# Two more theta tiles ahead of the branch between attention and the first MLP

### What is the reference?

```python
scores = scale * np.matmul(q, k.transpose(0, 1, 3, 2))       # 2 x 8 heads, 768 x 64
keep = (pos[None, :] < n_sink) | ((rel >= 0) & (rel < window))  # n_sink 4, window 128
a = softmax(np.where(keep, scores, -1e9));  x = a @ v         # x: 2 x 768 x 512
theta = x @ w_theta                                           # 512 x 512
y = einsum('ts,bsd->btd', w_tok_r, x * cos(theta)) + einsum('ts,bsd->btd', w_tok_i, x * sin(theta))
u = x + y;  x = u + np.maximum(u @ w_ch, 0.0)
h = np.maximum(x @ w_in, 0.0);  u, v = h[..., :512], h[..., 512:]
v_s = einsum('ts,bsd->btd', w_spatial, layernorm(v)) + b_spatial[None, :, None]
out = (u * v_s) @ w_out
```

### Which lines change?

Sets 4 and 5 of `xth` and `xtl` get places of their own, for tiles 2 and 3; theta tiles take other banks; each engine reads the flag `general` ahead of the last pair rather than at the branch; the last V product goes ahead of theta tile 0; theta tiles 2 and 3 are made ahead of the branch.

```diff
+        split_0 = z_at + GT * DM * 4
+        early = (split_0 + 6144, split_0 + 12288, split_0 + 12288 + 8 * K_COLS, v_d_at)
+        xth += [at(f"xth{4 + j}", early[2 * j], [P, KC, P], F32R) for j in range(2)]
+        xtl += [at(f"xtl{4 + j}", early[2 * j + 1], [P, KC, P], F32R) for j in range(2)]
...
-            return banks[(0, 2, 3, 1, 2, 3)[t // 2]][:, t % 2, :]
+            return banks[(0, 1, 2, 0, 3, 2)[t // 2]][:, t % 2, :]
+        def x_set(t):
+            return 2 + t if t in (2, 3) else (0, 0, 0, 2, 0, 2)[t // 2] + t % 2
...
# ScalarE
+            act.wait_ge(s_general, 2)
+            by_general = act.value_load(general[0:1, 0:1])
             pair(PAIRS - 1, 0, False, False)
             pair(PAIRS - 1, 1, False, True)
             copy_o(2 * PAIRS - 1, 1)
-            act.wait_ge(s_xt, 2 * 2 * PAIRS)
             for t in range(2, 4):
                 x_high(t)
-            act.wait_ge(s_general, 2)
-            with act.If(act.value_load(general[0:1, 0:1]) > 0):
+            act.wait_ge(s_xt, 2 * 2 * PAIRS)
+            with act.If(by_general > 0):
...
# VectorE
+            dve.wait_ge(s_general, 2)
+            by_general = dve.value_load(general[0:1, 0:1])
             pair(PAIRS - 1, 0, False, False)
             pair(PAIRS - 1, 1, False, True)
             weights(2 * PAIRS - 1, 1)
+            for t in range(2, 4):
+                x_low(t)
             normalise(2 * PAIRS - 1, PAIRS - 1, 1, 1)
             copy_x(2 * PAIRS - 1, PAIRS - 1, 1, 1)
-            for t in range(2, 4):
-                x_low(t)
-            with dve.If(dve.value_load(general[0:1, 0:1]) > 0):
+            with dve.If(by_general > 0):
...
# TensorE
+            pe.wait_ge(s_general, 2)
+            by_general = pe.value_load(general[0:1, 0:1])
             pair(PAIRS - 1, 0, False, False)
             pair(PAIRS - 1, 1, False, True)
+            times_v(2 * PAIRS * TILES - 1, TILES - 1, 2 * PAIRS - 1, PAIRS - 1, 1)
             pe.wait_ge(s_th_w, 2)
             pe.wait_ge(s_exp, 2 * (2 * PAIRS * TILES - 1))
             theta(0)
-            times_v(2 * PAIRS * TILES - 1, TILES - 1, 2 * PAIRS - 1, PAIRS - 1, 1)
+            turn_o(2 * PAIRS - 1, 1)
             theta(1)
-            turn_o(2 * PAIRS - 1, 1)
             turn_x(2 * PAIRS - 1, PAIRS - 1, 1, 1)
-            pe.wait_ge(s_general, 2)
-            with pe.If(pe.value_load(general[0:1, 0:1]) > 0):
+            pe.wait_ge(s_exp, 2 * 2 * PAIRS * TILES)
+            for t in range(2, 4):
+                theta(t)
+            with pe.If(by_general > 0):
...
-            for t in range(2, GT):
-                if t >= 4 * 2:
+            for t in range(4, GT):
+                if t // 2 in (3, 5):
                     pe.wait_ge(s_theta_used[t % 2], t // 2 - 2)
                 theta(t)
```

More of the change, by code:

```diff
@@ L118, in attn_moe_gmlp @@
         p_d = [at(f"p_d{b}", o + 3072 + 1024 * b, [P, 2, P], F32) for b in range(2)]
-        v_d = [at(f"v_d{b}", o + 5120 + 2560 * b, [P, TILES - 1, P], F32) for b in range(2)]
+        v_d_at = o + 5120
+        v_d = [at(f"v_d{b}", v_d_at + 2560 * b, [P, TILES - 1, P], F32) for b in range(2)]
         o += 10240
@@ L533, in x_high @@
             def x_high(t):
-                act.activation(xth[t % 4][:, :, :], x_t[:, :, t * P:(t + 1) * P], ACT.Copy).then_inc(s_xth[t % 2], 1)
+                act.activation(xth[x_set(t)][:, :, :], x_t[:, :, t * P:(t + 1) * P], ACT.Copy).then_inc(s_xth[t % 2], 1)
             def copy_pt(m, i):
@@ L608, in _ @@
                 for j in range(4):
-                    act.activation(xth[j][:, :, :], x_t[:, :, j * P:(j + 1) * P], ACT.Copy).then_inc(s_g_xth, 1)
+                    act.activation(xth[x_set(j)][:, :, :], x_t[:, :, j * P:(j + 1) * P], ACT.Copy).then_inc(s_g_xth, 1)
                 act.wait_ge(s_g_theta, 1)
@@ L817, in x_low @@
                 dve.wait_ge(s_xth[t % 2], t // 2 + 1)
-                dve.tensor_tensor(xtl[t % 4][:, :, :], x_t[:, :, t * P:(t + 1) * P], xth[t % 4][:, :, :].bitcast(F32),
+                dve.tensor_tensor(xtl[x_set(t)][:, :, :], x_t[:, :, t * P:(t + 1) * P], xth[x_set(t)][:, :, :].bitcast(F32),
                                   ALU.subtract).then_inc(s_xtl[t % 2], 1)
@@ L888, in _ @@
                 for b in range(2):
-                    dve.wait_ge(s_theta[b], 1)
+                    dve.wait_ge(s_theta[b], 2)
                 dve.tensor_scalar(g_sink[:, :], g_rel[:, :], g_rel[:, 0:1], lims[:, 0:1], ALU.subtract,
@@ L937, in _ @@
                     dve.wait_ge(s_g_xth, j + 1)
-                    dve.tensor_tensor(xtl[j][:, :, :], x_t[:, :, j * P:(j + 1) * P], xth[j][:, :, :].bitcast(F32),
+                    dve.tensor_tensor(xtl[x_set(j)][:, :, :], x_t[:, :, j * P:(j + 1) * P], xth[x_set(j)][:, :, :].bitcast(F32),
                                       ALU.subtract).then_inc(s_g_xtl, 1)
@@ L1157, in x_times_theta @@
                 for c in range(KC):
-                    mm = product(theta_ps(t), xth[t % 4][:, c, :], xtl[t % 4][:, c, :], th_hi[:, c, :],
+                    mm = product(theta_ps(t), xth[x_set(t)][:, c, :], xtl[x_set(t)][:, c, :], th_hi[:, c, :],
                                  th_lo[:, c, :], c == 0, c == KC - 1)
@@ L1241, in _ @@
                 pe.wait_ge(s_g_xtl, 4)
-                for j in range(2):
+                for j in range(4):
                     mm = x_times_theta(j)
```

### What did one profiled run look like?

The page is one execution under the profiler, slowest core; times in us unless marked ns, Lnnn a source line. Parts: engine busy times, 40 slices in busy tenths (PEclk is TensorE's granted clock), DMA queues, the critical chain, the costliest instruction groups (busy, mean ns, idle before and its releaser), DMA issues.

```text
span 454.5 us, 7202 instructions
## 1 busy us (share of the span) xinstructions
PE 431.5 (95%) x2712; PEld 368.7 (81%) x2712; DVE 227.4 (50%) x470; ACT 168.3 (37%) x420; POOL 189.4 (42%) x130
## 2 busy tenths in 40 slices
PE   0999999999978999999999999999999999999997
PEld 0676777777656889999999997887887889999885
DVE  5557887777636997233322646516415303333222
ACT  2436656656623983233323104325213211111221
POOL 3399987892000038886664400000000174442442
PEclk9999999999997999999999999999999999999999
DMA  3743545421000002003100023000002000000222
GB/s 117 278 149 124 203 147 163 150 84 43 1 2 5 1 3 91 0 1 134 52 2 0 1 99 143 1 0 1 0 0 93 0 0 1 0 0 0 93 93 92
DMA packets 9443, 26.94 MB, mean 59 GB/s; under 512 B 1216, under 2 KB 2240, under 8 KB 9408
## 3 DMA queue, kind: packets, MB, share of 16 engines
q1 hardware_dynamic: 7776, 21.24, 13.3%
q0 software_dynamic: 1344, 5.24, 3.2%
q10 hardware_dynamic: 288, 0.00, 0.0%
HBM read 23.33 MB, written 3.15 MB: 58 GB/s over the span
## 4 chain that ended last, share of the span: by engine, by line
PE 85%; POOL 6%; DVE 3%; DMA 2%; ACT 2%; issue 1%; ACTq 0%; SPq 0%; DVEq 0%; POOLq 0%
PE ps L1082 23%; PE ps L1084 22%; PE ps L1083 22%; PE ps L1139 6%; PE ps L1100 5%; PE ps L1118 2%; PE ps L1152 1%; PE ps L1146 1%; DMA lims_i<-in_window 1%; DMA k_raw<-in_k_t 1%; POOL th_lo L454 1%; POOL k_lo L428 1%; POOL q_lo L430 1%; PE ps L1120 1%; DVE x2l L1003 0%
## 5 line engine op out<-in xcount | busy, mean ns | idle before, releaser
L1082 PE MATMUL ps<-tok_hi,zl 128*128 128x384 f32 x192 | 64.2, 335 | 0.2 <-POOL zl L471 0.2
L1083 PE MATMUL ps<-tok_lo,zh 128*128 128x384 f32 x192 | 64.1, 334 | 0.0
L1084 PE MATMUL ps<-tok_hi,zh 128*128 128x384 f32 x192 | 64.1, 334 | 0.0
L529 ACT ACTIVATE probs<-ps,neg_max 128x160 f32<-128x160 f32 (+1 forms) x96 | 37.1, 399 | 44.7 <-DVE neg_max L806 44.5
L471 POOL TENSOR_TENSOR zl<-cos_sb,zh 128x768 fp32r<-128x768 f32 x8 | 18.9, 2368 | 64.2 <-ACT zh L637 64.2
L977 DVE TENSOR_TENSOR x_t<-ps,x_t 128x768 f32<-128x768 f32 x16 | 15.3, 957 | 58.9 <-PE ps L1084 58.8
L503 POOL DMA_DIRECT2D wo_raw<-in_moe_w_out x1 | 0.8, 782 | 86.0 <-PE ps L1084 86.0
L1082 PEld LDWEIGHTS ps<-tok_hi,zl 128*128 128x128 f32 x192 | 36.0, 188 | 0.6 <-POOL zl L471 0.6
L1083 PEld LDWEIGHTS ps<-tok_lo,zh 128*128 128x128 f32 x192 | 36.0, 188 | 0.0
L1084 PEld LDWEIGHTS ps<-tok_hi,zh 128*128 128x128 f32 x192 | 36.0, 188 | 0.0
L498 POOL TENSOR_TENSOR vl<-vn_sb,vh 128x768 fp32r<-128x768 f32 x8 | 19.6, 2446 | 37.2 <-ACT vh L687 37.2
(11 more groups left out here) (150 smaller groups left out, 1138.9 us busy)
## 6 DMA issues: line engine op xcount, KB each, us to landing
tok_raw<-in_w_tok SPq DMA_DIRECT2D x6, 768.0 KB, 6.8
k_raw<-in_k_t SPq DMA_DIRECT2D x8, 464.0 KB, 5.4
q_raw<-in_q_t SPq DMA_DIRECT2D x8, 384.0 KB, 3.6
v_raw<-in_v_p SPq DMA_DIRECT2D x8, 384.0 KB, 3.0
out<-o_sb SPq DMA_DIRECT2D x12, 256.0 KB, 2.0
sp_raw<-in_w_sp SPq DMA_DIRECT2D x3, 768.0 KB, 6.0
in_raw<-in_moe_w_in POOLq DMA_DIRECT2D x1, 2048.0 KB, 8.4
th_raw<-in_moe_w_theta POOLq DMA_DIRECT2D x1, 1024.0 KB, 5.6
```

Of the source, the lines that this page charges most:

```text
L529: act.activation(probs[i % 2][:, cols, h], s_ps[i % 2][:, h, cols], ACT.Exp, bias=neg_max[:, i % 2, h:h + 1], accum_out=sums[:, i, h:h + 1 ...
L1082: pe.matmul(dst, w_lo, m_hi, start=first, stop=False)
L1083: pe.matmul(dst, w_hi, m_lo, start=False, stop=False)
L1084: return pe.matmul(dst, w_hi, m_hi, start=False, stop=last)
```

### What were the times without the change?

| | |
|---|---|
| time, median of 3 runs | 457.25 us (455.58 to 458.42) |
| profiled execution, span | 454.5 us |
| TensorE busy | 431.5 us (95%) |
| TensorE share of the chain that ended last | 85% |
| VectorE busy | 227.4 us (50%) |
| ScalarE busy | 168.3 us (37%) |

### What was predicted before the run?

TensorE was taken as the bound. Hole from 4.1 to about 2.6 us, 0.7 us wait gone, slow products kept, less 0.4 us V wait and 0.7 us load: about 1.1 us gained, predicting 456.0 us, range 451.5 to 458.2.

### What happened to the run time?

New time over old: 0.984, so faster.

The changed kernel takes 450.12 us (median of 4 runs, 449.66 to 450.39), the kernel before 457.84 us beside it (455.58 to 458.47): a ratio of 0.984, 95% interval 0.9815 to 0.9864, or about 7.3 us less. Measured again on another chip it took 450.34 us against 457.53, ratio 0.9843 (0.982 to 0.9866). The forecast was 456.0 us with 451.5 as its lower end.

What follows compares the result with a forecast made beforehand.

Steps and rivals of the forecast that it cites:

- The hole is the jump, and the jump stays: TensorE's 4.09 us idle before the product at 138.50, read as the jump over a long general body, which stays.
- The hole shrinks from 4.1 to about 2.6 us, because only the flag's read leaves this place: TensorE's idle time at the branch falls from 4.1 to about 2.6 us; only the register load moves, into attention.
- The slow products stay, 2 us: Nine theta products after TensorE's idle time still run at 0.63 instead of 0.40 us, some 2 us more.
- The wait of 0.7 us for x_sb, the last normalised output, goes: TensorE's 0.72 us wait for x_sb, before the 4.09 us idle time, disappears.
- The last V product waits some 0.4 us for its probabilities: At the end of attention on TensorE, the last V product newly waits some 0.4 us for its probabilities.
- The register read costs about 0.7 us in attention: The flag's register load, moved to the pair boundary in attention, costs TensorE about 0.7 us there.
- VectorE's reductions start about as much earlier as TensorE's products: After the branch, VectorE's reductions start earlier by about the 1.1 us gained, so the token products follow.
- a hole under 1 us and a clock that holds: Fast case at TensorE's branch: 6 us less, about 451 us; chance 0.20 for all gains over 1%.

### Why was the prediction wrong?

The kernel became faster by 1.6%, 7 to 8 us, where the forecast added up 1.1 us. **The main cause: TensorE's jump over the general body was hidden behind theta products that were queued already**, in the changed kernel the 24 moved ones. In the changed kernel the product behind the branch follows 0.23 us after the last one ahead of it, where the kernel before had 4.09 us of idle and then nine products at 0.63 us. Holding TensorE's dispatcher (the part of the engine that reads instructions, waits and jumps) with one wait until those 24 products were done, and changing nothing else, brought 3.70 us of idle and the slow products back, and the time to 456.06 us against 456.64 for the kernel before. Between attention's last transposes but one and the first token product, where the change gained 6.86 us, that one wait gave back 5.3.

The steps, one by one:

- *The hole is the jump, and the jump stays.* Right, and it was the reading of the profile that carried it: two engines with a hole, the third with a short body without. With only the flag read early the hole stayed at 3.18 us of 4.09. It was not all of it, though: with the branch taken out of the kernel before, VectorE's rests held the same product for 2.13 us. The Trainium skill ("Runtime: NRT & Kernel Launch", Instruction fetch mechanics) says that a jump out of the fetched code stalls for a fetch. The trace agrees so far that instruction packets land in each hole and go with the branch (seven in 128 to 147 us in the changed kernel, one without the branch), while no run here tells the fetch from the rest of the jump.
- *The hole shrinks from 4.1 to about 2.6 us, because only the flag's read leaves this place.* This is the step that failed. It took the jump for time of TensorE, and moved it behind theta tile 3 with its whole length less 1.5 us for the read; the hole measured there is none, and the read alone turned out at 0.9 us. But the jump is taken by the dispatcher, and the products go on as long as some are queued. That the 24 products are moved, not saved, was true, and missed that moving them in front of a jump is itself the saving. In the kernel before the last transposes had to wait 0.72 us for x_sb, so that the queue was empty when the jump began: that is why it showed in full. The Trainium skill ("Advanced Engine Details and Errata", Engine Queue Depths) gives TensorE a queue of 64 instructions. The trace agrees with a deep queue as far as it goes: a jump of 3.2 us that ends by 139.82 began by 136.6, when 13 of the products were still to start. An instruction packet lands at 136.5, as one does early in the hole where the jump is bare. The last input that the work ahead of the jump waits for, x_sb, was ready at 132.0, so the dispatcher was held by something else until then; a full queue would do it, but no run shows that.
- *The slow products stay, 2 us.* Wrong as a consequence. The granted clock in the profile's 134 to 143 us is 1.00 instead of 0.62, with no idle time in it. Ten products take 2.3 us instead of 4.4, so their price of 2 us was right, and all of it was saved.
- *The wait of 0.7 us for x_sb, the last normalised output, goes.* Right. With TensorE's old order of the last V product and the transposes it was back at 0.72 us.
- *The last V product waits some 0.4 us for its probabilities.* Right: 0.34 us.
- *The register read costs about 0.7 us in attention.* Wrong. Four more of them left the time at 449.62 us, where 2.8 us more would have been due. At the branch it is hidden too, behind the 24 products: with the reads put back there the kernel took 450.61 us.
- *VectorE's reductions start about as much earlier as TensorE's products.* Roughly right, and it limits what is left. VectorE keeps a hole of 2.50 us and the first token product waits 0.46 us for its chain (for zl, the rests of x times its cosines, made last), 0.28 more than before. Taking the branch away from the changed kernel altogether gave 449.29 us and took 0.3 us out of the trace.

The sum as it was: 4.09 (hole) + 2.1 (slow products) + 0.72 (x_sb) - 0.34 (V) - 0.28 (zl) = 6.29 us, against 6.86 us measured from the last transposes but one to the first token product. Of the 0.57 us left, 0.54 lie in the last two groups of transposes: in the kernel before both run their full 0.49 and 0.55 us ahead of a wait, in the changed one the next product starts 0.25 us behind the start of each. The forecast had named this outcome, a hole under 1 us and a clock that holds, at about 451 us, but outside its own range and with a chance of 0.20 for all gains over 1%. It gave no way in which the hole could go; the queue was not thought of.

The parts are not additive. The flag read early alone gives 1.3 us (interval touching no change). Everything but the move of theta tiles 2 and 3 gives 5.4 us (452.17 against 457.55), since the new order and the sets' own homes let the jump begin while theta tile 1 is still worked off; so the move itself adds only about 2 us. TensorE's order of the tail alone, in the kernel before, gives 2.3 us. The branch removed from the kernel before gives 3.5 us, since the rests of tile 2 still hold the product for 2.13 us. The new banks were not tried alone.

### What carries over to other kernels?

- TensorE's jump over long code cost time only where its queue had run dry: put queued work that waits for nothing in front of it, and no semaphore wait between that work and the jump. For TensorE 24 products of 512 columns (5.5 us) hid a jump of over 3 us entirely, with at most 0.8 us to spare by an estimate from the instruction packets (one lands at 136.5 us, the product behind the jump starts 3.1 to 3.3 us later; where the jump is bare it starts 2.5 to 3.0 us later); 12 did so in part, with 2.32 us left of read and jump.
- Ask of each idle stretch what the dispatcher waited for last, not only what data came last, and check that the named releaser really ended there.
- Price idle time on TensorE with the slow products behind it: the 4.09 us cost 6.2.

### What did the runs show of the hardware?

- The slow stretch behind a hole doesn't follow the length of the hole. A hole of 1.49 us left the products at 0.39 us. One of 2.13 us brought about seven near 0.63 us, one of 3.70 us eight, one of 4.09 us nine, and one of 3.18 us thirteen: with the flag read early the hole was 0.9 us shorter, and most of that was given back. These are single profiles, and whether the same kernel gives the same number each time was not measured.
- The kernel before never had a mean granted clock of 1.00 in the 48 runs beside the experiments: 0.973 to 0.996, and its time rises as the clock falls (on one chip 455.38 us at 0.996, 461.92 us at 0.977). The changed kernel had 0.996 to 1.00 in its 8 runs, and its times lie within 1.3 us of each other; the 0.996 of the one with a profile is a lower clock in the first 60 us (0.97), not here. Whether the change took away the largest falls too is not shown: six of the 48 runs took over 460 us, which eight runs could miss by chance, and close relatives of the changed kernel without the hole had single runs at 0.98 (455.14 us with VectorE's jump put first, 455.57 us with the old order of the tail).
- Reading the flag costs VectorE 0.4 to 0.5 us at the branch (2.70 against 2.31 us, 2.96 against 2.50), TensorE 0.9 us when nothing is queued (4.09 against 3.18 us) and nothing that can be seen behind 24 queued products.
